# Layer 1's last two chunks as a two-phase pair of seven products, weight sums beside attention

**Profiler page.** The page is one execution under the profiler, slowest core; times in us unless marked ns, Lnnn a source line. Parts: engine busy times, 40 slices in busy tenths (PEclk is TensorE's granted clock), DMA queues, the critical chain, the costliest instruction groups (busy, mean ns, idle before and its releaser), DMA issues.

```text
span 1675.8 us, 24599 instructions
## 1 busy us (share of the span) xinstructions
PE 1665.8 (99%) x9334; PEld 1404.3 (84%) x9334; DVE 941.1 (56%) x1319; ACT 796.9 (48%) x1289; POOL 256.7 (15%) x287
## 2 busy tenths in 40 slices
PE   9999999999999999999999999999999999999998
PEld 7878778777787777887888887889988998998898
DVE  6664434434344343443563557669667867795684
ACT  5543333333333333333343556675476557555743
POOL 5423313223132131330000024000000000000000
PEclk9999999999999999999999999999999999999999
DMA  6544223232232321323565557657556665756563
GB/s 176 143 139 128 88 79 98 68 102 77 81 94 70 108 77 62 104 79 135 203 236 176 179 198 274 226 207 261 202 207 247 206 212 194 254 181 238 185 215 135
DMA packets 145901, 265.82 MB, mean 159 GB/s; under 512 B 42368, under 2 KB 86912, under 8 KB 133504
## 3 DMA queue, kind: packets, MB, share of 16 engines
q1 hardware_dynamic: 145792, 264.28, 47.4%
HBM read 198.18 MB, written 66.06 MB: 158 GB/s over the span
## 4 chain that ended last, share of the span: by engine, by line
PE 97%; DVE 1%; DMA 1%; ACT 0%; issue 0%; POOL 0%; ACTq 0%; DVEq 0%; POOLq 0%
PE ps_y L1566 26%; PE ps_h L1524 25%; PE ps_y L1616 9%; PE ps_y L1657 8%; PE ps_a L1657 8%; PE ps_a L1616 5%; PE ps_h L1616 4%; PE ps_h L1657 3%; PE ps_a L1474 2%; PE ps_a L1498 2%; PE ps_a L1511 2%; PE ps_a L1488 1%; DMA w_out_ops<-stage 1%; PE ps_y L1406 0%; PE ps_a L1423 0%; PE ps_y L1444 0%
## 5 line engine op out<-in xcount | busy, mean ns | idle before, releaser
L1524 PE MATMUL ps_h<-xc,w_hi 128*128 128x512 f32 x1264 | 399.0, 397 | 0.0
L1566 PE MATMUL ps_y<-g_hl,w_hi 128*128 128x512 f32 x1152 | 365.3, 398 | 0.5 <-DVE g_hl L1137 0.5
L1131 DVE TENSOR_TENSOR sq_f<-act_f 128x512 f32<-128x512 f32 x144 | 108.0, 750 | 414.2 <-ACT act_f L844 414.2
L1524 PEld LDWEIGHTS ps_h<-xc,w_hi 128*128 128x128 f32 x1264 | 230.6, 188 | 52.8 <-issue 9.2
L1566 PEld LDWEIGHTS ps_y<-g_hl,w_hi 128*128 128x128 f32 x1152 | 209.6, 188 | 55.5 <-issue 16.7
L844 ACT ACTIVATE act_f<-ps_h 128x512 f32<-128x512 f32 x144 | 86.0, 598 | 346.3 <-PE ps_h L1524 345.5
L1524 PE MATMUL ps_h<-xc,w_lo 128*128 128x512 f32 x632 | 247.1, 391 | 0.0
L1566 PE MATMUL ps_y<-g_hl,w_lo 128*128 128x512 f32 x576 | 225.2, 391 | 0.0
L1616 PE MATMUL ps_y<-w_hi,xc 128*128 128x512 f32 x448 | 145.7, 389 | 0.0
L1524 PEld LDWEIGHTS ps_h<-xc,w_lo 128*128 128x128 f32 x632 | 118.6, 188 | 25.9
L701 POOL TENSOR_TENSOR kv_raw<-kv_raw 72x512 f32<-72x512 f32 x112 | 121.2, 1082 | 117.3 <-DMA kv_raw<-in_k 112.9
(11 more groups left out here) (169 smaller groups left out, 2383.2 us busy)
## 6 DMA issues: line engine op xcount, KB each, us to landing
xc<-w_out_ops SPq DMA_DIRECT2D x56, 1024.0 KB, 5.1
xc<-w_in_ops SPq DMA_DIRECT2D x32, 1536.0 KB, 6.7
xc<-attn_out_hl SPq DMA_DIRECT2D x32, 512.0 KB, 3.9
attn_out_hl<-xo_hl SPq DMA_DIRECT2D x56, 288.0 KB, 2.3
stage<-in_moe_w_in SPq DMA_DIRECT2D x32, 256.0 KB, 3.7
stage<-in_moe_w_out SPq DMA_DIRECT2D x32, 256.0 KB, 4.4
w_in_ops<-wq_hl SPq DMA_DIRECT2D x8, 1024.0 KB, 5.7
xc<-w_in_ops SPq DMA_DIRECT2D x32, 256.0 KB, 6.9
```

The costliest lines, as they stand in the source:

```text
L1131: nc.vector.tensor_tensor(sq_f[:, f % 2, :], act_f[:, f % 2, :], act_f[:, f % 2, :], ALU.mult).then_inc(square_done, 1)
L1524: mm = nc.tensor.matmul(ps_h[:, f % 2, :], left[:, f, kd * P:(kd + 1) * P], xc[:, buf, right, kd, :], start=(kd == 0 and n == 0), stop=(kd ...
L1566: mm = nc.tensor.matmul(ps_y[:, m, :], left, right, start=(f == 0 and n == 0), stop=(f == NF - 1 and n == 2))
```

**Starting point.**

- median time of 3 runs: 1677.48 us (1676.97 to 1677.78)
- the profiled execution: its time, its span: 1677.61 us, 1675.8 us
- TensorE matmul busy: 1665.8 us (99%), 9334 matmuls
- VectorE busy: 941.1 us (56%)
- ScalarE busy: 796.9 us (48%)
- GpSimd busy: 256.7 us (15%)
- granted TensorE clock, mean: 0.999 of full speed
- bytes moved: 265.82 MB, 159 GB/s

**Computes.**

```python
k_p = k.reshape(B, H, S // 8, 8, D).mean(axis=3)       # B, H, S, D = 8, 8, 576, 64
v_p = v.reshape(B, H, S // 8, 8, D).mean(axis=3)
scores = np.matmul(q, k_p.transpose(0, 1, 3, 2)) / np.sqrt(D)
attn = np.exp(scores - scores.max(-1, keepdims=True))
attn = attn / (attn.sum(-1, keepdims=True) + 1e-09)
x = np.matmul(attn, v_p).transpose(0, 2, 1, 3).reshape(B * S, H * D)
h = np.maximum(x @ w_in, 0.0)                           # 4608x512 @ 512x2048
x = (h * h) @ w_out                                     # 4608x2048 @ 2048x512
h = x @ w_in2
g = np.where(h >= 1, h, np.where(h <= -1, 0.0, (h + 1) ** 2 / 4))
out = g @ w_out2
```

**Modification.** Layer 1 runs seven plain chunks (NS = 7), each with attention slots. Its last two chunks are made a pair, which runs after layer 2's first chunk and ahead of the four layer 2 pairs. In the second phase of this pair the weights are the stationary operand and the matmuls have 512 columns, and its output goes to the intermediate array. The block sums of both layers' weights are made as 64 half blocks, one per step, in chunks 1 to 5: GpSimd sums, ScalarE and VectorE split, SyncE loads and stores. The plain blocks are stored from the weights as they lie split in SBUF. The attention of batches 1 to 7 becomes one line of 56 units whose slots are spread over the seven chunks; the output for the two chunks of the pair is stored unsplit. The loops over chunks are unrolled.

```diff
+    NPAIR1 = 1
+    NS = NC - 2 * NPAIR1
+    SPLIT_END = NS * CHUNK
+    NUT = (B - 1) * NU
+    SLOTS = 3 * NUT + 3
     YS = NF - 1 + MT
...
-    PIECE = {1: 0, 2: 1, 4: 2, 5: 3, 6: 4, 7: 5, 3: 6}
+    PIECE = {1: 0, 2: 1, 4: 2, 6: 3, 7: 4, 5: 5, 3: 6}
     INPUT = {1: B11, 2: B21, 3: B22, 4: T4, 5: T1, 6: T2, 7: T3}
     ROLE = {1: 0, 6: 0, 7: 0, 2: 1, 4: 2, 5: 3, 3: 3}
     ORDER1 = [1, 2, 6, 4, 7, 5]
     ORDER2 = [1, 4, 2, 6, 5, 7, 3]
-    OPERAND2 = {1: 0, 2: 1, 3: 2, 5: 3, 6: 4, 7: 5, 4: 6}
+    OPERAND2 = {1: 0, 2: 1, 3: 2, 5: 3, 7: 4, 4: 5, 6: 6}
     LOADS = NP + NPROD
+    LAYER = [0] * NPAIR1 + [1] * (NPAIR - NPAIR1)
+    FIRST_CHUNK = [NS + 2 * p for p in range(NPAIR1)] + [1 + 2 * p for p in range(NPAIR - NPAIR1)]
...
-    KV_ORDER = [(0, 0), (0, 1), (1, 0), (0, 2), (1, 1), (0, 3), (1, 2), (1, 3)]
-    KV_LOAD_SLOT = [None, None, 1, 2, 4, 8, 10, 14]
-    KV_POOL_SLOT = [0, 1, 3, 7, 9, 13, 15, 18]
+    KV_SLOT = {}
+    for hp in range(NUT // 2):
+        KV_SLOT[(0, hp)] = max(6 * hp - 5, 0)
+        KV_SLOT[(1, hp)] = 6 * hp + 3
+    KV_ORDER = sorted(KV_SLOT, key=KV_SLOT.get)
+    KV_POOL_SLOT = [KV_SLOT[kv] for kv in KV_ORDER]
+    KV_LOAD_SLOT = [None, None] + [at + 1 for at in KV_POOL_SLOT[:-2]]
...
+        SUMS = [(out_side, layer, n, j) for layer in range(2) for out_side in range(2) for n in range(NP) for j in range(2)]
+        SUM_STEP = [(c, f) for c in range(1, NS - 1) for f in range(2 if c == 1 else 0, NF)]
+        assert len(SUMS) + 2 <= len(SUM_STEP)
+        SUM_LOADS = [3 - out_side for out_side, layer, n, j in SUMS]
+
+        def sum_at(c, f, late):
+
+            h = SUM_STEP.index((c, f)) - late if (c, f) in SUM_STEP else -1
+            return h if 0 <= h < len(SUMS) else None
...
+        def split_columns(u):
+
+            return min(max(SPLIT_END - (1 + u // NU) * S - u % 2 * HALF, 0), HALF)
+
+        def x_hi_count(u):
+
+            return NU + sum(split_columns(w) > 0 for w in range(u + 1))
...
-        def chunk_slots(f, side):
-
-
-            at = 2 * f + side
-            return [s for s in ([at] if at < 2 else [2, 3] if at == 2 else [at + 1]) if s < SLOTS]
+        SLOT_RATIO = min(1.25, (2 * NF * NS - 8 - 26) / (SLOTS - 28))
+        SLOT_AT = [s if s < 3 else s - 1 if s < 28 else 26 + int((s - 27) * SLOT_RATIO) for s in range(SLOTS)]
+
+        def chunk_slots(c, f, side):
+
+            at = 2 * NF * c.off + 2 * f + side
+            return [s for s in range(SLOTS) if SLOT_AT[s] == at]
...
+            def load_sum(h):
+                out_side, layer, n, j = SUMS[h]
+                if h == 0:
+                    for m in range(MT):
+                        sp.wait_ge(y_stored[m], DMA)
+                if h >= 2:
+                    sp.wait_ge(sum_ready, h - 1)
+                into, done = sum_raw[h % 2], sum_loaded[h % 2]
+                if out_side:
+                    rows = (w_out, w_out2)[layer].rearrange("(n i p) (x j c) -> j n i p x c", i=2, x=2, c=P, p=P)[j, n]
+                    for i in range(2):
+                        sp.dma_start(into[:, 2 * i * P:2 * (i + 1) * P].rearrange("p (x c) -> p x c", x=2), rows[i]
+                                     ).then_inc(done, DMA)
+                else:
+                    cols = (w_in, w_in2)[layer].rearrange("(x j p) (n c) -> x j n p c", x=2, p=P, c=2 * P)
+                    sp.dma_start(into[:, 0:2 * P], cols[0, j, n]).then_inc(done, DMA)
+                    sp.dma_start(into[:, 2 * P:3 * P], cols[1, j, n][:, P:2 * P]).then_inc(done, DMA)
+                    sp.dma_start(into[:, 3 * P:4 * P], cols[1, j, n][:, 0:P]).then_inc(done, DMA)
+
+            def store_sum(h):
+                out_side, layer, n, j = SUMS[h]
+                sp.wait_ge(sum_ready, h + 1)
+                for l, half in enumerate((sum_hi, sum_lo)):
+                    if out_side:
+                        into = wo[layer].rearrange("o p s (l j c) -> l j s p o c", l=2, j=2)[l, j, n]
+                    else:
+                        into = wq[layer].rearrange("n p (o l j c) -> l j n p o c", l=2, j=2, c=P)[l, j, n]
+                    sp.dma_start(into[:, 3:, :], half.rearrange("p (o c) -> p o c", o=4).bitcast(F32)
+                                 ).then_inc(sum_stored, DMA)
+
+            def store_in_blocks(layer, n, done):
+                for l, half in enumerate((w_hi, w_lo)):
+                    into = wq[layer][n].rearrange("p (o l c) -> l p o c", l=2, c=2 * P)[l]
+                    sp.dma_start(into[:, 0:2, :], half[:, 2 * n, 0:DM].rearrange("p (o c) -> p o c", o=2).bitcast(F32)
+                                 ).then_inc(done, DMA)
+                    sp.dma_start(into[:, 2, :], half[:, 2 * n + 1, 2 * P:DM].bitcast(F32)).then_inc(done, DMA)
+
+            def store_out_blocks(layer, n, done):
+                for l, half in enumerate((w_hi, w_lo)):
+                    into = wo[layer].rearrange("o p s (l c) -> s l p o c", l=2)[n, l]
+                    sp.dma_start(into[:, 0:2, :], half[:, 2 * n:2 * n + 2, DM:DM + 2 * P].bitcast(F32)).then_inc(done, DMA)
+                    sp.dma_start(into[:, 2, :], half[:, 2 * n + 1, DM + 2 * P:].bitcast(F32)).then_inc(done, DMA)
...
+            for c in range(NS):
+                for f in range(NF):
+                    if c == 0 and f + 4 < NF:
+                        load_w(f + 4, w_in, w_out, f + 4)
+                    if c and f == (0 if c == NS - 1 else 1):
+                        store_y(At(c - 1))
+                    if c == NS - 1:
+                        if f == 0:
+                            for m in range(MT):
+                                sp.wait_ge(y_stored[m], DMA * (NS - 1))
+                        if f == 5:
+                            for hp in range(KD):
+                                load_y(At(NS), 1, hp)
+                        if f >= 6 and f % 2 == 0:
+                            n = (f - 6) // 2
+                            sp.wait_ge(w_ready, NF - 3 + 2 * n + 2)
+                            store_in_blocks(1, n, in2_stored[n])
+                    for side in range(2):
+                        for s in chunk_slots(At(c), f, side):
+                            attention_slot(At(1), s)
+                        load_x_at(c, 2 * NF * c + 2 * f + side)
+                    if c == NS - 1:
+                        load_w(NF + f, w_in2, w_out2, f)
+                    h = sum_at(c, f, 2)
+                    if h is not None:
+                        store_sum(h)
+                    h = sum_at(c, f, 0)
+                    if h is not None:
+                        load_sum(h)
+                    if c in (1, 2) and f % 2:
+                        n = f // 2
+                        if c == 1 and n == 0:
+                            sp.wait_ge(w_first, 6)
+                            sp.wait_ge(w_ready, NF - 3)
+                        (store_in_blocks if c == 1 else store_out_blocks)(0, n, blocks1_stored)
...
+            def make_sum(h):
+                out_side, layer, n, j = SUMS[h]
+                b = [sum_raw[h % 2][:, i * P:(i + 1) * P] for i in range(4)]
+                if out_side:
+                    steps = [(b[0], b[1], b[0], ALU.subtract), (b[1], b[3], b[1], ALU.subtract),
+                             (b[3], b[3], b[0], ALU.subtract), (b[2], b[3], b[2], ALU.subtract)]
                 else:
-                    pool.wait_ge(g_ready, NC * NF)
-                nc.gpsimd.tensor_tensor(sums[:, 0], b12, b11, ALU.subtract).then_inc(wo_sum_done, 1)
-                nc.gpsimd.tensor_tensor(sums[:, 2], b22, b12, ALU.subtract).then_inc(wo_sum_done, 1)
-                pool.wait_ge(wo_sum_done, 4 * n + 1)
-                nc.gpsimd.tensor_tensor(sums[:, 1], b22, sums[:, 0], ALU.subtract).then_inc(wo_sum_done, 1)
-                pool.wait_ge(wo_sum_done, 4 * n + 3)
-                nc.gpsimd.tensor_tensor(sums[:, 3], sums[:, 1], b21, ALU.subtract).then_inc(wo_sum_done, 1)
+                    steps = [(b[2], b[1], b[2], ALU.add), (b[1], b[0], b[1], ALU.subtract),
+                             (b[0], b[2], b[0], ALU.subtract), (b[3], b[3], b[0], ALU.subtract)]
+                pool.wait_ge(sum_loaded[h % 2], DMA * sum(SUM_LOADS[h % 2:h + 1:2]))
+                for i, (into, left, right, op) in enumerate(steps):
+                    if i:
+                        pool.wait_ge(sum_done, 4 * h + i)
+                    nc.gpsimd.tensor_tensor(into, left, right, op).then_inc(sum_done, 1)
...
+            def sum_high(h):
+                act.wait_ge(sum_done, 4 * (h + 1))
+                if h:
+                    act.wait_ge(sum_stored, 2 * DMA * h)
+                nc.scalar.copy(sum_hi, sum_raw[h % 2]).then_inc(sum_hi_done, 1)
...
+            def square(g, n, h, ready):
+
+                at = 4 * g + n
+                r = act_f[:, at % 2, :]
+                act.wait_ge(ready, g + 1)
+                nc.scalar.activation(r, h, ACT.Relu).then_inc(pair_relu, 1)
+                act.wait_ge(pair_relu, at + 1)
```

(151 more changed lines are left out.)

332 lines of the change are left out of this document (116 added, 216 removed).

**Forecast.** TensorE was taken as the bound, so time is matmul count times spacing plus new waits: 1677.5 - 21.8 + 2.5 = 1658 us. Range 1654 to 1666 us in 8 of 10; faster 0.91.

**Outcome.** New time over old: 1.0228, so slower.

| | |
|---|---|
| time before, beside these runs | 1677.45 us (4 runs, 1676.97 to 1677.78) |
| time after | 1715.94 us (4 runs, 1712.28 to 1718.13) |
| ratio after to before | 1.0228, 95% interval 1.0207 to 1.0248 |
| profiled execution after: time, span | 1717.45 us, 1715.4 us |

A forecast was written before the change was run, and what follows sets the result against it.

The forecast's parts named there:

- What bounds the kernel: Whole span: TensorE bounds the kernel wherever the change acts, busy 1665.8 of 1675.8 us.
- 96 matmuls fewer, 21.8 us: Layer 1's last two chunks: 768 matmuls become 672 as a pair; 96 x 0.2267 us saves 21.8 us.
- Attention stretched over free slots changes nothing: Layer 1 attention: keeps its 56 units and matmuls; spreading them cannot speed up an already full TensorE.
- The half sums fit beside attention: Steps beside attention: VectorE 40%, ScalarE 36% busy, so roughly 1.5 us per step on each fits about 6.8 us.
- The allowance of 2.5 us for new waits: New waits add 2.5 us, above all at the layer seam, where weight loads, splits and attention meet.
- The strongest way to a slower kernel: ScalarE waits for stores queued behind attention's waits on SyncE: 64 x 0.4 us, 26 us, giving 1681 us; slower 0.05.

**Why the prediction was wrong.**

The forecast was 1658 us, and the kernel took 1715.9. The main cause of the slower time is the single buffer for the high and the low half of a half sum (what is made of one of the 64 half blocks), reused at a bad place in ScalarE's order. ScalarE waited ahead of each step's own work until the store of the half sum before had landed (190 us in 48 waits), and SyncE issued that store only at the end of a step. Given two buffers, with nothing else changed, the kernel took 1665.2 us. With the splitting copy also moved behind the step's activation, and VectorE's low half with it, it took 1654.1 us, 1.45% faster than before (1677.7 beside it).

- **What bounds the kernel: right, until the change broke it.** TensorE was full before. In 200 to 680 us of the changed kernel it is idle for 37.0 us and runs at a mean granted clock of 0.94 (54.6 us of the 480 at its 1.2 GHz level). About 6% of its 443 busy us there is 27 us. The two make 64 us, against 63.1 us between the changed kernel and the one with the half sums left out.
- **96 matmuls fewer, 21.8 us: the count was right, the price a little off.** The forecast took 0.2267 us per matmul for both phases of the pair. In the second phase they took 0.2333 us (48 in 11.20 us), so the pair lasts 154.65 us against 174.1 us for two plain chunks (768 x 0.2267): 19.4 us. The kernel without half sums was nonetheless 25.0 us faster than before. TensorE's waits for other engines, most of them around layer 2's first chunk, fell from 5.1 to 2.1 us. The kernel before also had a dip of the clock there (0.98 over 85 us, an estimated 1.7 us), which is gone. Some 1 us stays unexplained.
- **Attention stretched over free slots changes nothing: right.** With the half sums left out no wait of TensorE on attention is to be seen.
- **The half sums fit beside attention because VectorE and ScalarE are free 60% of the time: this is the step that failed.** The work does fit: with two buffers and a later split both engines do all of it, and TensorE is idle for 0.3 us of the 480. The forecast put its amount too high, at 1.5 us per step on each engine; the copy took 0.62 us on ScalarE and the low half 0.77 us on VectorE. GpSimd's four sums, 2.3 us per half sum, had no term. What the busy shares cannot show is order. ScalarE was idle for 6.65 us at a stretch, with its activation and then attention's copy standing behind a copy that could not run.
- **The allowance of 2.5 us for new waits, "at the layer seam above all": off by 60 us and in the wrong place.** No new wait shows at the seam. The waits came in chunks 1 to 5, where the half sums are made.
- **The strongest way to a slower kernel, ScalarE waiting for the last store before it may overwrite the buffer: the mechanism was named rightly, and priced at 0.4 us per half sum, 26 us in all, inside a chance of 5%.** A second buffer gave back 50.8 of 63.1 us, or 0.8 us for each of the 64. The other 12 us came from the same copy waiting for GpSimd's four sums. They vanished both when GpSimd made only one of the four (1653.1 us) and when the copy merely moved behind the step's activation (1654.1 us). The price was low because it left out the clock, whose low stretches are worth 27 of the 64 us. It was also low because the slack was never worked out. ScalarE asked for the buffers 2.0 us on average after the low half was ready. The store was issued 1.2 us after it on average, and its two transfers landed 4.4 us later. With the store issued half a step earlier, and one buffer still, the kernel took 1672.3 us.
- **Traffic was not it.** The kernel with two buffers and the later split moves the same bytes with its DMA engines busier (78% against 68% in the same 200 us). Leaving out all stores, with the wait for them, gave 1659.7 us, only 5.4 us less than the two buffers.

The Trainium skill's page "Perfetto Trace Analysis", section "DMA Instruction — HWDGE (DVE, Sync)", says of the semaphore update at the end of a transfer that it "can cause a surprisingly long delay especially when the write target is HBM". No run here shows how long that update takes; a transfer of 256 KB to memory took 3.3 to 3.4 us (median) from issue to landing, update included. The Trainium skill's page "TensorE: Matmul & The Clock Gate", section "What's actually happening", has an idle TensorE fall to 1.2 GHz. The traces agree: with 37.0 us of idle time in waits of up to 4.4 us the mean clock was 0.94, and 0.50 just behind a stop of 2.63 us; with no idle time it was 1.00.

**What to carry to other kernels.**

Background work that "fits" by busy shares has to be checked by its place in each in-order queue: for every wait that it brings, ask when its releaser is issued, when that lands, and what critical work stands behind the wait. Put such work behind the step's own work and give it a second buffer before judging it. Here each alone gave 31.5 or 50.8 us, and both gave 61.8 of 63.1. When a forecast names a mechanism for the other side, work out its slack from the timeline instead of giving it a round price: here 0.4 us was put where 0.8 us was measured.

**What the runs showed of the hardware.**

- Idle time of TensorE has a second price, and not in proportion. With 16.1 us idle in 480, in waits of at most 1.9 us, the granted clock stayed at 1.00; with 19.2 us, in waits of up to 4.5 us, it was 0.97, about 14 us more (0.03 of 461 busy us). In the traces the clock has two levels only, full and half.
- Matmuls of 512 columns had a spacing of 0.2267 us in one part of the kernel and 0.2333 us in another (48 in 11.20 us) at full clock, with no wait in either. The cause was not looked for.
- A GpSimd sum of 128x128 took 0.57 us on average and 0.46 us at the least, against 1.17 us for one of 72x512: a quarter of the columns cost about half the time. The sums of a half block, each of which waits for the one before, started 0.54 us apart (median).
- A store of 2 x 256 KB from the on-chip buffer to memory landed 4.4 us on average after its first transfer was issued, 3.4 us at the least and 7.7 us at the most, with the DMA engines busy 68% of the time in 200 to 680 us.
